# TensorE's outer loop unrolled, one more half of dense operands made early, row loads in pairs, and a later start for GpSimd's weight pieces

### What does this kernel compute?

```python
for t in range(S):                                   # _attn_ref
    state = alpha[:, :, t, :, None] * state + np.einsum('bhd,bhe->bhde', k[:, :, t], v[:, :, t])
    y[:, :, t] = np.einsum('bhd,bhde->bhe', q[:, :, t], state)
...
for e in range(E):                                   # _moe_ref: E = 8, D = 384, F = 1024
    mask = expert_idx == e
    h = np.maximum(x[mask] @ w1[e], 0.0)
    out[mask] = gate_w[mask, None] * (h @ w2[e])
...
for e in range(E):                                   # _moe2_ref: E = 4, D = 384, F = 1024
    h = np.maximum(x @ w1[e], 0.0)
    out += p[:, e:e + 1] * (h @ w2[e])
```

### What was edited?

Five edits. TensorE's two hardware loops over the dense mixture become straight code. The second half of the first dense expert's w1 operands (`first_high(0, 1)`, `first_sums(0, 1)`, `first_low(0, 1, ...)`) is made before the first rows are taken up, where it was made in the first unit. A row load moves two tiles instead of one, and for the first group the third and fourth loads wait until the second has landed. GpSimd's subtraction for a weight piece in step n waits until VectorE has made `total` for step n + 1. Two small VectorE jobs move: the three parts of `embeddings` from behind the state update of steps 7 to 9 to between `total` and `cum` of the decays 9 to 11, and `shares` from step 20 to step 22.

```diff
--- before.py
+++ after.py
...
@@ -389,10 +390,10 @@
 
         PICKS = 4
 
-        sum_turns = [("w1", 0, 0), ("x", 0, 0)]
+        sum_turns = [("w1", 0, 0), ("w1", 0, 1), ("x", 0, 0)]
         for p in range(PASSES):
             g, e = divmod(p, E2)
-            sum_turns += [("w1", p, 1)]
+            sum_turns += [("w1", p, 1)] * (p > 0)
             sum_turns += [("x", g, 1)] * (e == 0) + [("x", g + 1, 0)] * (e == E2 - 1 and g < GROUPS - 1)
             sum_turns += [("w1", p + 1, 0)] * (p < PASSES - 1)
 
@@ -507,9 +508,12 @@
                 sp.dma_start(w2_raw[:, :, :], w2b[p % E2].rearrange("(g p) n -> p g n", p=P)).then_inc(w2_loaded, 16)
 
             def load_rows(g):
-                for i in range(GT):
-                    row = (g * GT + i) * P
-                    sp.dma_start(row_tiles[:, i, :], y_dram[row:row + P, :]).then_inc(rows_loaded[i], 16)
+                for i in range(GT // 2):
+                    if g == 0 and i == 2:
+                        sp.wait_ge(rows_loaded[1], 16)
+                    row = (g * GT + 2 * i) * P
+                    sp.dma_start(row_tiles[:, 2 * i:2 * i + 2, :],
+                                 y_dram[row:row + 2 * P, :].rearrange("(n p) d -> p n d", p=P)).then_inc(rows_loaded[i], 16)
 
             def store(g, b, tiles):
                 for s in range(0, SUB, tiles):
@@ -572,6 +576,7 @@
                 if FIRST_PART + LAG <= least < FIRST_PART + LAG + PARTS:
                     part = bass.ds((n - (FIRST_PART + LAG)) * PART, PART)
                     pool.wait_ge(part_hi, n - (FIRST_PART + LAG - 1))
+                    pool.wait_ge(total_made, n + 2)
                     pool.tensor_tensor(w_lo[:, part], w_raw[:, part], w_hi[:, part].bitcast(F32),
                                        ALU.subtract).then_inc(part_lo, 1)
 
@@ -834,7 +839,7 @@
 
 
             def turn_rows_of(o, i, loads):
-                pe.wait_ge(rows_loaded[i], loads * 16)
+                pe.wait_ge(rows_loaded[i // 2], loads * 16)
                 for k in range(KT):
                     last = pe.transpose(o[:, k * P:(k + 1) * P], row_tiles[:, i, k * P:(k + 1) * P], ident[:, :])
                 last.then_inc(rows_turned, 1)
@@ -952,10 +957,10 @@
             for i in range(SUB):
                 turn_rows_of(d_y[i], i, 1)
             quads(0, 0, 0, 0, 0, begin=True)
-            with pe.Fori(0, GROUPS - 1) as g:
+            for g in range(GROUPS - 1):
                 for e in range(E2):
                     expert(g, e, True)
-            with pe.Fori(0, E2 - 1) as e:
+            for e in range(E2 - 1):
                 expert(GROUPS - 1, e, False)
             expert(GROUPS - 1, E2 - 1, False, final=True)
 
@@ -1183,7 +1188,7 @@
                 act.copy(d_first[:, :], d_one[:, :]).then_inc(one_copied, 1)
                 act.wait_ge(seven_ready, n + 1)
                 act.copy(seven[:, :], d_seven[:, :]).then_inc(seven_copied, 1)
-                if q == 0:
+                if q == 0 and p > 0:
                     first_high(p, 1)
                 if q == 1:
                     second_high(p, 1)
@@ -1207,6 +1212,7 @@
                     keep_raw(d_seven, i, GT * (g + 1) + i + 1)
 
             first_high(0, 0)
+            first_high(0, 1)
             for i in range(2):
                 keep_raw(d_y[i], i, i + 1)
             x_high(0, 0)
@@ -1261,8 +1267,11 @@
                 dve.reciprocal(pairs(starts[:, :])[:, :, 0:1],
                                pairs(suf[j][:, :])[:, :, 0:1]).then_inc(dve_order, own.one())
                 dve.tensor_tensor(total[:, :, :], gate0[:, bass.ds(m, 1), :].rearrange("p o a -> p a o"),
-                                  pairs(suf[j][:, :])[:, :, 0:1], ALU.mult).then_inc(dve_order, own.one())
+                                  pairs(suf[j][:, :])[:, :, 0:1], ALU.mult).then_inc(total_made, 1)
                 dve.wait_ge(dve_order, own.now())
+                dve.wait_ge(total_made, m + 1)
+                if least in (9, 10, 11):
+                    embeddings(least - 9)
                 dve.tensor_tensor_scan(cum[j][:, :], here, starts[:, :], 0.0,
                                        ALU.mult, ALU.add).then_inc(dve_order, own.one())
                 if least >= 4:
@@ -1302,7 +1311,7 @@
             decay(1, 1, 0, 1)
             mask(0, 0)
             decay(2, 2, 0, 2)
-            ahead, each = own.n, 4
+            ahead, each = own.n, 3
 
             def step(n, b, c, least):
                 if least < STEPS - 1:
@@ -1320,9 +1329,7 @@
                     update(n, b, c, least)
                 if least in (2, 4, 5):
                     constants(least)
-                if least in (7, 8, 9):
-                    embeddings(least - 7)
-                if least == STEPS - 4:
+                if least == STEPS - 2:
                     shares()
 
             def gate_range():
@@ -1726,7 +1733,7 @@
                 g, e = divmod(p, E2)
                 b, j = divmod(q, 2)
                 x_turn = (g, 1) if q == 1 and e == 0 else (g + 1, 0) if q == 2 and e == E2 - 1 and g < GROUPS - 1 else None
-                first = (p, 1) if q == 0 else (p + 1, 0) if q == 3 and p < PASSES - 1 else None
+                first = (p, 1) if q == 0 and p > 0 else (p + 1, 0) if q == 3 and p < PASSES - 1 else None
 
                 def rest(o, r, t, place):
                     dve.wait_ge(act_high, 4 * n + place)
@@ -1767,6 +1774,9 @@
             first_sums(0, 0)
             first_low(0, 0, 0)
             first_low(0, 0, 1)
+            first_sums(0, 1)
+            first_low(0, 1, 0)
+            first_low(0, 1, 1)
             for i in range(2, SUB):
                 dve.wait_ge(rows_turned, i + 1)
                 dve.tensor_copy(raw[:, :, i * P:(i + 1) * P], d_y[i][:, 0:MODEL].rearrange("p (k t) -> p k t", t=P)
```

More of the change, by code:

```diff
@@ L225, in build @@
         decay_ready = sem("decay_ready")
+        total_made = sem("total_made")
         first_loaded = sem("first_loaded")
@@ L292, in build @@
         down_copied = sem("down_copied")
-        rows_loaded = [sem(f"rows_loaded{i}") for i in range(GT)]
+        rows_loaded = [sem(f"rows_loaded{i}") for i in range(GT // 2)]
         rows_turned = sem("rows_turned")
```

### Where does the old version spend its time?

One profiled execution on the slowest core, in us unless ns is written; L12 is line 12 of the kernel. 1 busy time (PEld: TensorE's weight loads), 2 busy tenths in 40 slices (PEclk: granted clock), 3 DMA queues, 4 the chain that ended last, 5 costly groups with the idle time before them and its releaser, 6 DMA issues.

```text
span 1250.3 us, 23045 instructions
## 1 busy us (share of the span) xinstructions
PE 1192.0 (95%) x8837; PEld 1149.2 (92%) x8838; DVE 669.2 (54%) x1139; ACT 505.9 (40%) x958; POOL 137.7 (11%) x133
## 2 busy tenths in 40 slices
PE   7989669999999959999999999999999999999999
PEld 7878559899989859999999999999999999999998
DVE  8999653443444354635455564545464656363633
ACT  5667414553545343324242432333333333242321
POOL 4466212221222100000000000000000000000000
PEclk9999979999999979999999999999999999999999
DMA  6887322444244232020302140302011131111001
GB/s 235 273 255 238 101 94 89 145 145 138 90 160 173 82 110 100 16 87 1 102 1 102 51 153 1 102 1 90 12 57 45 52 101 51 51 44 56 0 1 51
DMA packets 57313, 114.31 MB, mean 91 GB/s; under 512 B 7616, under 2 KB 37312, under 8 KB 57232
## 3 DMA queue, kind: packets, MB, share of 16 engines
q1 hardware_dynamic: 50256, 97.66, 23.4%
q0 software_dynamic: 3520, 10.82, 2.6%
q10 hardware_dynamic: 3456, 4.72, 1.0%
HBM read 98.43 MB, written 14.75 MB: 91 GB/s over the span
## 4 chain that ended last, share of the span: by engine, by line
PE 86%; DVE 8%; issue 3%; DMA 2%; ACT 0%; POOL 0%; SPq 0%; DVEq 0%; POOLq 0%; ACTq 0%
PE bank L843 21%; PE bank L845 21%; PE bank L844 21%; PE bank L765 3%; PE bank L777 3%; PE bank L766 3%; PE bank L767 3%; PE bank L779 3%; PE bank L778 3%; DVE suf L1258 2%; PE bank L788 2%; DVE scores L1279 1%; DVE total L1263 1%; PE bank L752 1%; DMA inputs<-gated 1%
## 5 line engine op out<-in xcount | busy, mean ns | idle before, releaser
L1178 ACT ACTIVATE act_hi<-bank 128x512 fp32r<-128x512 f32 x192 | 114.8, 599 | 388.0 <-PE bank L845 382.1
L843 PE MATMUL bank<-w_hi,act_hi 128*128 128x384 f32 x768 | 262.3, 342 | 0.0
L845 PE MATMUL bank<-w_hi,act_lo 128*128 128x384 f32 x768 | 260.1, 339 | 0.0
L844 PE MATMUL bank<-w_lo,act_hi 128*128 128x384 f32 x768 | 259.8, 338 | 0.0
L1733 DVE SCALAR_TENSOR_TENSOR act_lo<-bank,act_hi 128x512 fp32r<-128x512 f32 x192 | 132.5, 691 | 156.9 <-ACT act_hi L1178 153.3
L1742 DVE TENSOR_TENSOR bank<-bank,seven 128x512 f32<-128x512 f32 x96 | 67.2, 700 | 200.6 <-PE bank L845 198.0
L843 PE MATMUL bank<-xs_hi,w_hi 128*128 128x256 f32 x576 | 162.8, 283 | 9.9 <-DVE act_lo L1733 4.1
L844 PE MATMUL bank<-xs_lo,w_hi 128*128 128x256 f32 x576 | 161.4, 280 | 0.0
L845 PE MATMUL bank<-xs_hi,w_lo 128*128 128x256 f32 x576 | 161.2, 280 | 0.0
L844 PEld LDWEIGHTS bank<-w_lo,act_hi 128*128 128x128 f32 x768 | 146.2, 190 | 0.0
L843 PEld LDWEIGHTS bank<-w_hi,act_hi 128*128 128x128 f32 x768 | 145.6, 190 | 0.0
(11 more groups left out here) (228 smaller groups left out, 2143.3 us busy)
## 6 DMA issues: line engine op xcount, KB each, us to landing
w_raw<-w1b SPq DMA_DIRECT2D x12, 1536.0 KB, 6.6
w_raw<-w2b SPq DMA_DIRECT2D x12, 1536.0 KB, 7.0
inputs<-qka SPq DMA_DIRECT2D x24, 512.0 KB, 4.7
w_raw<-w1a SPq DMA_DIRECT2D x7, 1536.0 KB, 7.3
w_raw<-w2a SPq DMA_DIRECT2D x7, 1536.0 KB, 6.9
inputs<-gated SPq DMA_DIRECT2D x24, 256.5 KB, 3.1
vin<-v SPq DMA_DIRECT2D x24, 256.0 KB, 4.3
x_rows<-x_sb ACTq DMA_DIRECT2D x24, 192.0 KB, 2.8
```

The costliest lines, as they stand in the source:

```text
L843: pe.matmul(o, hi, x_hi, start=first, stop=False, skip_group_check=True)
L844: pe.matmul(o, hi, x_lo, start=False, stop=False, skip_group_check=True)
L845: return pe.matmul(o, lo, x_hi, start=False, stop=True, skip_group_check=True)
L1178: act.activation(act_part(act_hi, j, r, t), both(o), ACT.Relu).then_inc(act_high, 1)
```

### What were the times without the change?

| | before |
| --- | --- |
| time, median of 3 runs | 1250.6 us (1248.2 to 1250.64) |
| profiled execution: its time, its span | 1252.06 us, 1250.3 us |
| granted TensorE clock, mean over the span | 0.978 |
| TensorE matmuls busy | 1192.0 us (95%), 8837 instructions |
| VectorE busy | 669.2 us (54%) |
| ScalarE busy | 505.9 us (40%) |
| GpSimd busy | 137.7 us (11%) |
| attention ends, first mixture runs, dense mixture runs | about 150 us, 160 to 438 us, 440 to 1250 us |

### What did the forecast say?

TensorE was taken to bound the kernel, so only its idle or slowed stretches could be won: loop end 4.5, attention 7, start of the dense mixture 1.2, together 12.7 us of 1250.6, so about 1238 us, range 1232 to 1244.

### Faster or slower?

Change in run time: -0.85%.

| | before | after |
| --- | --- | --- |
| time, median | 1249.88 us (1248.2 to 1250.64, 4 runs) | 1238.91 us (1238.15 to 1239.45, 4 runs) |
| ratio after to before | | 0.9915, 95% interval 0.9902 to 0.9927 |
| profiled execution: time, span | 1252.06 us, 1250.3 us | 1238.7 us, 1237.0 us |
| granted clock, mean over the span | 0.978 | 0.983 |

The change makes the kernel 11.0 us faster; the forecast was 1238.

A forecast was written before the change was run, and what follows sets the result against it.

The forecast's parts named there:

- Loop end: Back edge of TensorE's loop: 31 missing matmuls are 4.1 us, straight code removes the jump; taken as 4.5 us.
- feared fetch gaps: Rival: longer straight code fetched during weight loads, eight gaps of 2 us, one per expert, 1254 us; slower given 0.03.
- Attention: Attention steps: VectorE's two-operand work waits for GpSimd and TensorE then waits; 5.7 us plus 1.3 us for shares, 7 us.
- The embeddings: Attention steps with embeddings: TensorE idles 1.50 and 1.68 us in two of them; 3.2 us to win.
- Shares: End of attention: moving shares away from there may give 1.3 us more, an estimate.
- The weight pieces: Nine attention steps with a weight piece: TensorE idles 0.28 us in one such step; 2.5 us in all.
- Row loads: Start of the dense mixture: third row tile lands 4.00 us after issue; two pair loads shorten that by an estimated 1.2 us.
- Early operands: Start of the dense mixture: second half of w1 operands made early fills waits of ScalarE and VectorE; nothing expected.

### Why was the prediction right?

The forecast was 1238 us (1232 to 1244), faster. Measured were 1238.91 us against 1249.88 before, ratio 0.9915 (0.9902 to 0.9927). The main cause is attention, 5.5 us by the traces, where GpSimd's instructions held small VectorE operations; then the loop's jump on TensorE, 4.5 us; then 0.3 us at the start of the dense mixture. That is 10.3 us of the 11.0. Undoing the edits agrees in order and roughly in size: with all three attention edits undone the kernel took 1246.3 us, 7.4 more than the changed one; with the two loops back it took 1242.8, 3.9 more.

- **Loop end, forecast 4.5 us: right in mechanism and size.** The loops put back brought one gap of 2.8 us without issue and a clock of 0.59 in the 4 us stretch behind it, 3.9 us by the medians. Counted from the end of TensorE's 4.2 us stall at the start of the dense mixture to the end of the program it is 783.2 us with the loops and 778.7 without them, 4.5 us. The loop of three iterations has no gap. The feared fetch gaps in the longer straight code didn't come: the profile shows no idle time of TensorE behind that stall. (The price of that rival, 1254 us "with nothing won elsewhere", is a slip: eight gaps of 2 us on top of 1250.6 us are 1266.6, and 1254 is what is left when everything else is won.) One measurement lies lower: the kernel with the loop and start edits alone had a ratio of 0.9983 (0.9973 to 0.9992) to the kernel before, which is 2.1 us, with 1.0 to 3.4 inside the interval. In its trace the part behind the stall is 778.6 us, so the loop's gain is whole; from the last scores group to the first matmul behind attention it is 15.5 us against 13.9 in the kernel before, since the granted clock was 0.64 from 138 to 142 us and 1.00 there before.
- **Attention, forecast 7 us: right mechanism for embeddings and shares, sum 1.5 us too high by the trace.** Attention shortened by 5.5 us (84.59 to 79.11 us from the ninth scores group to the last); undoing the three edits cost 6.1 us by the same distance and 7.4 by the medians. The embeddings were put at 3.2 us from two idle times of TensorE; the three steps they left shortened by 3.0 us (19.18 to 16.14), the two before them, into which two of the three parts moved, grew by 0.6, so the move brought 2.5. Shares were put at 1.3 us, an estimate; put back alone they cost 1.6 us in the step (6.19 against 4.62) and 2.0 in the time. Both come from VectorE operations of 8 to 96 elements a partition that GpSimd's products hold, 1.18 us instead of 0.17.
- **The weight pieces, forecast 2.5 us as nine times 0.28: the size nearly, the place not.** This is the step that failed: "as TensorE is otherwise busy all through a step" took away the idle time of TensorE and assumed that the step gets shorter by it. It didn't. The eight steps took 5.45 us before and 5.42 after, although total fell from 0.93 to 0.17 us; only the ninth, the step behind them, got shorter (5.47 to 4.21 us). A second round of the same length, ScalarE's (x_sb copy, squares, gate checks, weight cast, yt_sb copy, and TensorE's product of yt_sb and turn, which stands between the two copies), took over. It was shown by moving ScalarE's 0.5 us cast: with the wait for total the steps fell to 5.05 us, without it they stayed at 5.45. GpSimd's wait for total earns its 1.8 us (1240.7 without it) elsewhere: 0.8 us in the three steps ahead of the eight, which have weight pieces too, and 1.3 us in the step behind them, where ScalarE has no more cast to make (4.21 us against 5.54). With embeddings and shares in their old places it is worth only 0.6 us by the distances, with the cast moved 4.4 us (1237.7 against 1242.1). That the term came near its size is luck.
- **Row loads, forecast 1.2 us: too much.** The trace gives 0.3 us. The first pair took 3.29 us to land, where the first single tile let TensorE start 2.47 us after its issue, and all twelve transposes then ran one after another behind it, 2.84 us. The term looked at one transfer and not at the work that had been done while it was under way: the four tiles were done 6.17 us after the first issue, against 6.46 before.
- **Early operands, forecast nothing: not contradicted.** The stall that follows is 4.22 us with and without them: it begins with ScalarE's copy of the last row tile, which TensorE's transposes release, and 1.73 us of it is VectorE making low parts of w2, which the edit leaves where they were. With these and the row loads undone the kernel took 1240.3 us, 1.4 more by the medians, ratio 0.9925 (0.9909 to 0.9942); that isn't told from the changed kernel's 0.9915. In its one trace 1.5 us is a later return of TensorE's clock behind the stall. That was seen in one of eight profiled executions with the start edits and in both without them, so they may be worth more than 0.3 us; it stays open.

The terms as forecast add up to 12.7 us, against 11.0 measured. The spans alone would have flattered the forecast: they differ by 13.3 us, but the mean granted clock was 0.978 in the one before and 0.983 in the one after. The return of the clock behind the stall came 3 us later in the one before, which is 1.5 us (784.6 us from the stall to the end, against 778.7 and the loops' 4.5). Another 1.6 us lies where no edit acts, in the stretch from 10 to 20 us, first before, then after:

```profile
10.00:20.00 10.00, 7.52 (x90) 6.36 (x92) 9.34 (x16) 3.40 (x9) 5.00 (x4) 0.83 0.48 167
```
```profile
10.00:20.00 10.00, 7.75 (x111) 6.67 (x111) 8.89 (x17) 3.18 (x8) 5.05 (x5) 1.00 0.61 208
```

The scores group that started at 24.86 us before starts at 23.27 after, 1.6 us earlier, ahead of all work that was moved; in the kernel with only embeddings and shares put back, which has the same code there, it starts at 26.33.

### What carries over to other kernels?

Before counting an idle time as a gain, measure the distance between equal groups and look for a second round through another engine with nearly the same length; two rounds within a per cent of each other, as the two here, have to be shortened together. Small VectorE operations in SBUF are best placed in the time in which GpSimd isn't reading SBUF: the price is the rest of GpSimd's instruction, here up to 1.1 us for work of 0.17 us. Count the steps that such work moves into along with those that it leaves. A hardware loop on TensorE is worth writing out where its jump shows a gap in issue; look behind the gap too, since the clock was lower there. To compare two profiled executions, count from one fixed event to another in which the clock does the same, not from start to end.

### What did the runs show of the hardware?

- A reciprocal of 24 elements a partition was not held by GpSimd's product (0.30 us at 130.05, inside the product from 129.94 to 131.22), while the multiplication behind it was (0.95 us), and so was a one-input multiplication by a scalar (1.25 us, at 128.76). The Trainium skill, SBUF — State Buffer, section "SBUF: two separate sides", names VectorE operations with two SBUF inputs, or in a mode that uses both ports, as those that contend; the rows fit that, if the scalar operation ran in such a mode, which no run here shows.
- After the same stall of 4.1 to 4.2 us at the start of the dense mixture the clock was back at full speed about 3 us after TensorE went on in some executions, and about 6 us after in others (in the kernel before it went on at 465.70 and reached 18 matmuls in 2 us only from 471.70 on), and no edit is shown to explain it. The late return costs 1.5 us: 780.1 and 780.2 us from the stall's end to the program's end in two kernels with the straight code, 778.6 to 778.7 in six others. The ten times of the kernel with embeddings and shares put back ran from 1242.3 us at a mean clock of 0.984 to 1250.2 us at 0.978; 0.006 of 1245 us is 7.5 us, so by this estimate the clock can account for it. The Trainium skill, TensorE: Matmul & The Clock Gate, section "What's actually happening", says that the count of slow matmuls differs between runs of one kernel; that agrees, and here the spread is as large as what the attention edits bring.
- A TensorE jump back over four experts' code cost 2.8 us without issue, a jump back over one expert's code nothing that the trace shows.
